# Chunk 1 split ahead of the first keys, and 17 unread products around the first scores

## The diff under test

Chunk 1 is split by GpSimd right after chunk 0. The low halves of the first job's keys go from GpSimd to VectorE (first_keys_low). The low parts of chunk 0 on GpSimd wait for both early multiplies of VectorE. TensorE makes 6 products of the 128x128 identity with itself before the early scores and 11 after them, into a bank that nothing reads before it is overwritten, and does both groups of early transposes before the early values. ScalarE takes the early transposes later among its queries and keys, and makes the second keys before the early splits; VectorE makes both query halves and both key halves before the early splits.

```diff
--- before.py
+++ after.py
@@ -98,6 +98,8 @@
 ADDED = (False, False, True, False, True, False, True)
 
 FILL = (0, 2, 2, 3, 3, 3, 11)
+
+WARM = (6, 11)
 
 LAST = ((0, 0), (1, 0), (0, 1), (1, 1), (2, 0), (2, 1), (3, 0), (3, 1))
 
@@ -693,13 +695,12 @@
         def _(pool):
 
 
-            done = {"chunks": 0, "parts": 0, "keys": 0}
+            done = {"chunks": 0, "parts": 0, "keys": 2}
 
             def keys_low(n, h):
 
                 pool.wait_ge(s_kh, 2 * n + h + 1)
-                if 2 * n + h:
-                    pool.wait_ge(s_kl, 2 * n + h)
+                pool.wait_ge(s_kl, 2 * n + h)
                 pool.wait_ge(s_w, done["chunks"])
                 if done["parts"]:
                     pool.wait_ge(s_part, done["parts"])
@@ -722,7 +723,7 @@
 
             def split_chunk(i):
                 pool.wait_ge(s_raw[i % 2], 16 * (i // 2 + 1))
-                if done["keys"]:
+                if done["keys"] > 2:
                     pool.wait_ge(s_kl, done["keys"])
                 done["chunks"] += 1
                 c = SPLIT_FOR[i]
@@ -735,6 +736,9 @@
                     a, b = CW // 2 * j, CW // 2 * (j + 1)
                     nc.gpsimd.tensor_copy(dst[:, 0, a:b], w_raw[:, i % 2, a:b]).then_inc(s_whi, 1)
                     pool.wait_ge(s_whi, 2 * i + j + 1)
+                if i == 0:
+
+                    pool.wait_ge(s_enm, 2)
                 for j in range(PIECES):
                     a, b = CW // PIECES * j, CW // PIECES * (j + 1)
                     low = nc.gpsimd.tensor_tensor(dst[:, 1, a:b], w_raw[:, i % 2, a:b], dst[:, 0, a:b].bitcast(F32),
@@ -797,8 +801,6 @@
                                     base=0, pattern=[[-1, P]], channel_multiplier=1).then_inc(s_ident, 1)
             masks()
             split_chunk(0)
-            keys_low(0, 0)
-            keys_low(0, 1)
             split_chunk(1)
 
             for c in range(-1, NCHUNK):
@@ -1036,12 +1038,19 @@
                                                     skip_group_check=True)
                     last.then_inc(s_last, 1)
 
+            def warm(n):
+
+                for _ in range(n):
+                    nc.tensor.matmul(bank(1)[:, 0:P], ident[:, :], ident[:, :], start=True, stop=True, skip_group_check=True)
+
+            pe.wait_ge(s_ident, 2)
+            warm(WARM[0])
             early_scores(0)
             early_scores(1)
-            pe.wait_ge(s_ident, 2)
+            warm(WARM[1])
             early_transposes(0)
+            early_transposes(1)
             early_values(0)
-            early_transposes(1)
             early_values(1)
             pe.wait_ge(s_zero, 1)
             for c in range(-1, NCHUNK):
@@ -1195,15 +1204,15 @@
                 act.dma_start(e_cols(k0_raw, g), e_cols(k0T, g)).then_inc(s_ek[g], 16)
             early_exp(0)
             early_exp(1)
-            early_take(0)
             queries_end(0)
             queries_high(0, 0)
-            early_take(1)
+            early_take(0)
             queries_high(0, 1)
             keys_high(0, 0)
+            early_take(1)
+            keys_high(0, 1)
             early_split(0)
             early_split(1)
-            keys_high(0, 1)
             keys_masked(0, 0)
             keys_masked(0, 1)
 
@@ -1320,6 +1329,12 @@
                 nc.vector.scalar_tensor_tensor(q_mask[0:D, h, :], raw(n)[0][0:D, h, BLK:SQ - BLK], SCALE,
                                                q_twice[0:D, h, :].bitcast(F32), ALU.mult, ALU.subtract).then_inc(s_ql, 1)
 
+            def first_keys_low(h):
+
+                dve.wait_ge(s_kh, h + 1)
+                nc.vector.tensor_tensor(k_both[D:P, h, :], raw(0)[1][D:P, h, :], k_both[D:P, h, :].bitcast(F32),
+                                        ALU.subtract).then_inc(s_kl, 1)
+
             def row_max(n, r):
                 dve.wait_ge(s_sc, ROWS * n + max(r, 1) + 1)
                 nc.vector.tensor_reduce(nmax[:, r:r + 1], scored(r), op=ALU.max,
@@ -1441,9 +1456,11 @@
             early_sum(1)
             early_multiply(1)
             queries_low(0, 0)
+            queries_low(0, 1)
+            first_keys_low(0)
+            first_keys_low(1)
             early_split(0)
             early_split(1)
-            queries_low(0, 1)
 
             for place in range(-STEP, STEP * (NCHUNK - 1)):
                 c, i = place // STEP, place % STEP
```

## The computation

```python
scores = scale * np.matmul(q, k.transpose(0, 1, 3, 2))
mask = (pos[:, None] // 64) >= (pos[None, :] // 64)
scores = np.where(mask, scores, -1000000000.0)
scores = scores - np.max(scores, axis=-1, keepdims=True)
attn = np.exp(scores)
attn = attn / (np.sum(attn, axis=-1, keepdims=True) + 1e-09)
attn_out = np.matmul(attn, v)
x = np.ascontiguousarray(attn_out.transpose(0, 2, 1, 3)).reshape(B * S, H * D)
h = x @ moe_w_in
x = (h * (1.0 / (1.0 + np.exp(-h)))) @ moe_w_out
h = x @ moe2_w_in
out = (h * (1.0 / (1.0 + np.exp(-1.702 * h)))) @ moe2_w_out
```

## Where the time went without the edit

| | |
|---|---|
| median of 3 runs | 953.96 us (953.8 to 953.96) |
| profiled execution | 953.47 us, span 951.7 us |
| mean granted TensorE clock | 0.995 |
| TensorE matmul busy | 931.2 us, 98% of the span |
| VectorE busy | 533.1 us, 56% |
| ScalarE busy | 385.4 us, 40% |
| GpSimd busy | 303.7 us, 32% |
| chain that ended last | 90% TensorE, 4% VectorE, 1% each ScalarE, GpSimd and issue |

### Its profile

One profiled execution on the slowest core, in us unless ns is written; L12 is line 12 of the kernel. 1 busy time (PEld: TensorE's weight loads), 2 busy tenths in 40 slices (PEclk: granted clock), 3 DMA queues, 4 the chain that ended last, 5 costly groups with the idle time before them and its releaser, 6 DMA issues.

```text
span 951.7 us, 14423 instructions
## 1 busy us (share of the span) xinstructions
PE 931.2 (98%) x5304; PEld 796.3 (84%) x5304; DVE 533.1 (56%) x1094; ACT 385.4 (40%) x854; POOL 303.7 (32%) x410
## 2 busy tenths in 40 slices
PE   5899999999999999999999999999999999999998
PEld 4788877877778777877788888999999999999997
DVE  4888665765565566655535426454655454744443
ACT  4667544443444344534323323232443233523232
POOL 5998446665453464335717200000000000000000
PEclk7999999999999999999999999999999999999999
DMA  9553785797588863897528986344354434363431
GB/s 243 166 149 126 217 274 154 260 311 241 164 274 273 281 191 100 267 299 234 218 78 302 358 315 221 113 121 121 112 167 131 123 111 128 105 196 105 132 101 67
DMA packets 65190, 179.57 MB, mean 189 GB/s; under 512 B 7136, under 2 KB 8800, under 8 KB 59232
## 3 DMA queue, kind: packets, MB, share of 16 engines
q1 hardware_dynamic: 64688, 177.99, 58.4%
q10 hardware_dynamic: 432, 0.66, 0.2%
HBM read 130.02 MB, written 44.56 MB: 183 GB/s over the span
## 4 chain that ended last, share of the span: by engine, by line
PE 90%; DVE 4%; ACT 1%; POOL 1%; issue 1%; ACTq 0%; POOLq 0%
PE ps_y L958 20%; PE ps_y L1016 12%; PE ps_h L941 7%; PE ps_a L1017 6%; PE ps_h L943 6%; PE ps_h L942 6%; PE ps_a L921 5%; PE ps_a L909 4%; PE ps_a L989 3%; PE ps_a L992 3%; PE ps_a L991 3%; PE ps_h L989 3%; PE ps_h L992 2%; PE ps_h L991 2%; PE ps_a L889 2%; PE ps_a L861 2%
## 5 line engine op out<-in xcount | busy, mean ns | idle before, releaser
L958 PE MATMUL ps_y<-g_hi,w_hl 128*128 128x512 f32 (+1 forms) x640 | 189.2, 378 | 0.1
L1016 PE MATMUL ps_y<-o_hi,w_out 128*128 128x512 f32 x368 | 139.9, 391 | 0.0
L958 PEld LDWEIGHTS ps_y<-g_hi,w_hl 128*128 128x128 f32 x640 | 111.9, 189 | 16.9 <-DVE g_lo L1361 0.6
L1143 ACT ACTIVATE g_f<-ps_h 128x512 f32<-128x512 f32 (+1 forms) x72 | 41.5, 577 | 191.9 <-PE ps_h L943 191.9
L958 PE MATMUL ps_y<-g_lo,w_hl 128*128 128x512 f32 (+1 forms) x320 | 118.5, 370 | 0.0
L1356 DVE SCALAR_TENSOR_TENSOR g_f<-g_f,ps_h 128x512 f32<-128x512 f32 (+1 forms) x72 | 47.3, 657 | 122.5 <-ACT g_f L1143 122.0
L941 PE MATMUL ps_h<-x_hi,w_hl 128*128 128x512 f32 (+1 forms) x288 | 113.5, 394 | 0.9 <-POOL w_hl L740 0.9
L943 PE MATMUL ps_h<-x_lo,w_hl 128*128 128x512 f32 (+1 forms) x288 | 109.5, 380 | 0.0
L942 PE MATMUL ps_h<-x_hi,w_hl 128*128 128x512 f32 (+1 forms) x288 | 109.0, 379 | 0.0
L1017 PE MATMUL ps_a<-o_hi,w_out 128*128 128x256 f32 x368 | 103.0, 280 | 0.0
L1124 ACT ACTIVATE p_sb<-ps_a,nmax 128x512 f32<-128x512 f32 (+4 forms) x128 | 72.4, 573 | 70.5 <-DVE nmax L1325 70.2
(11 more groups left out here) (137 smaller groups left out, 1906.4 us busy)
## 6 DMA issues: line engine op xcount, KB each, us to landing
w_form<-f_split SPq DMA_DIRECT2D x168, 256.0 KB, 2.7
w_hl<-w_split SPq DMA_DIRECT2D x30, 1024.0 KB, 7.5
w_raw<-w_chunks SPq DMA_DIRECT2D x42, 512.0 KB, 5.4
w_split<-w_hl SPq DMA_DIRECT2D x16, 1024.0 KB, 7.8
f_split<-stage SPq DMA_DIRECT2D x24, 512.0 KB, 5.5
o_split<-stage SPq DMA_DIRECT2D x16, 512.0 KB, 4.3
w_out<-o_split SPq DMA_DIRECT2D x16, 512.0 KB, 7.2
k_raw<-kT SPq DMA_DIRECT2D x28, 288.0 KB, 5.9
```

What stands on the lines that cost most here:

```text
L958: last = nc.tensor.matmul(bank_y(t, k), lhs, rhs, start=(part == 0 and f == 0 and (t > 0 or k % 2 == 0)), stop=(part == 2 and f == NF - 1) ...
L1016: nc.tensor.matmul(y_main(k), lhs, rhs[:, h, 0:512], start=begin, stop=end, skip_group_check=True)
```

## Timing with the edit

About level: a run takes 0.24% less time than it did.

Over 13 runs of each, the changed kernel takes 951.43 us (median; 950.27 to 953.55) against 953.96 us (953.71 to 954.87) before: a ratio of 0.9976, 95% interval 0.9968 to 0.9984, so it is faster by 2.5 us between the medians, or by 0.24% as the ratio (which weighs all runs) has it. Its profiled execution has a span of 949.1 us, against 951.7 us. The forecast of 951.6 us was met; where the gain comes from turned out otherwise.

A forecast was written before the change was run, and what follows sets the result against it. No one engine was taken to bound the first 44 us; the chain of waits goes through GpSimd until 43.9 us. GpSimd's 2.4 us, with nothing added for the clock, took 953.96 to 951.6 us, range 949.0 to 954.4.

The forecast's parts named there:

- What bounds the stretch: First 44 us: no one engine bounds; waits go through GpSimd until 43.9 us, so its gain lasts if attention keeps up.
- The source of the gain: GpSimd's early work: two key subtractions, 1.40 us the first, go to VectorE and chunk 1 goes ahead of them.
- The landing of chunk 2: Chunk 2's load, issued 4 us later with the same bytes behind it, was put to land near 23.6 us.
- the cut: GpSimd's chunk 2 starts at 23.6 instead of 26.03 us, held by its load: 2.4 us stays of 4 us.
- The clock and the products: TensorE, 12 to 21.5 us: 17 products fill idle time; perhaps 2 us go, attention follows GpSimd, nothing added to the sum.
- ScalarE standing at the keys: ScalarE's early work: standing for late-landing keys before taking the second transposes eats some of TensorE's perhaps 2 us.
- The other side of the forecast: ScalarE waits for keys, VectorE slows, chunk 2 passes 26 us: all 1 to 2 us later, 955.5 us; slower 0.07.

## Afterwards

### Why the number was right and its named source was not

The change made the kernel 2.5 us faster (951.43 us against 953.96), and 951.6 us had been forecast. The main cause is the new order of TensorE's, ScalarE's and VectorE's early work, not GpSimd's: with these orders alone the kernel took 950.83 us, where the same kernel with the old orders took 953.87 us and the one with the whole change 950.47 us (all three with the fifth job's key and query loads issued earlier, so that a late landing did not mask them). With GpSimd's part alone and the same loads early, on the same chip as the orders alone, it took 953.54 us. By the medians the orders give 3.0 of 3.4 us; by the ratios to the kernel before on each chip they give 2.0 of 3.5 us, so their share is the larger one but its size is uncertain. What the orders do is seen on the engines of the kernel before, first ScalarE, then VectorE:

```profile
17.11 0.67 ACT L1098 ACTIVATE k_both<-k_raw 128x576 fp32r<-128x576 f32 x1
...
19.89 1.72 DVE L1320 SCALAR_TENSOR_TENSOR q_mask<-q_raw,q_twice 64x384 fp32r<-64x384 f32 x1
21.53 0.94 DVE L1325 TENSOR_REDUCE nmax<-ps_a 128x1 f32<-128x576 f32 x2
```

and of the changed kernel:

```profile
13.58 0.68 ACT L1107 ACTIVATE k_both<-k_raw 128x576 fp32r<-128x576 f32 x1 [0.57 <-DMA k_raw<-kT]
...
12.94 1.54 DVE L1329 SCALAR_TENSOR_TENSOR q_mask<-q_raw,q_twice 64x384 fp32r<-64x384 f32 x2
14.51 2.38 DVE L1335 TENSOR_TENSOR k_both<-k_raw,k_both 64x576 fp32r<-64x576 f32 x2
...
18.13 0.94 DVE L1340 TENSOR_REDUCE nmax<-ps_a 128x1 f32<-128x576 f32 x2
```

ScalarE makes the first keys (k_both) at 13.58 instead of 17.11 us, because they no longer stand behind the second early transposes. VectorE makes both query halves (q_mask) from 12.94 us, for the most part in time in which it had nothing to do before; the second one had stood at 19.89 us, for 1.72 us, right ahead of the first row maxima (nmax). These start at 18.13 instead of 21.53 us. Both feeders of TensorE come earlier by this: GpSimd, which waited for those keys, and the attention side. With the orders alone the first keys are made at 14.55 us and the first row maxima start at 19.68 us, so a part of what these rows show is the rest of the change, or when the loads landed.

Point by point:

- **What bounds the stretch.** The prediction held that the chain of waits goes through GpSimd until 43.9 us and that the attention side (the first job's row maxima, exponentials and products) has to keep up. Both held. In the kernel before TensorE stood only 0.93 us for GpSimd at 43.93 us, which is how far the attention side was ahead of it. With GpSimd's part of the change alone chunk 1 was started 4.5 us earlier (16.93 instead of 21.41 us) and the time was 953.54 us, 0.3 us less than without: the chain had moved to VectorE and ScalarE (VectorE's row maxima, behind the key halves it had taken over, started 1.1 us later).
- **The source of the gain.** The prediction gave the gain to the two key subtractions that leave GpSimd and to chunk 1 ahead of them. This step failed. It left out that GpSimd's 5.29 us of standing for ScalarE's keys can also be taken away by making the keys earlier; the change does that too: ScalarE makes them 3.5 us earlier, and with the subtractions put back on GpSimd, in the changed kernel, chunk 1 still started at 17.56 us.
- **The landing of chunk 2.** The prediction first had chunk 2 start 4 us earlier, and then cut this to 2.4 us, because its load would be issued 4 us later with the same bytes behind it and land near 23.6 us. The first figure was right (3.9 us measured) and the cut was wrong. The load was issued at 17.51 us, when the queues had run nearly dry (a DMA share of 0.14 between 17 and 18 us), took 3.8 us instead of 12.5, and landed at 21.3 us, before GpSimd was through with chunk 1. The 12.5 us were for the most part time in a queue, and that time scatters: in six traces in which this load was issued between 11.7 and 12.6 us it landed anywhere from 19.6 to 25.1 us, and in five in which it was issued between 16.8 and 18.0 us, from 20.4 to 21.6 us. The Trainium skill, "DMA: Bandwidth & Descriptors", section on queues, rings and completion order, says that each DMA engine consumes the descriptors of a ring in order, but that a later transfer of the same issuing engine may be complete before an earlier one. The traces agree with both: the load issued at 12.24 us in the changed kernel without chunk 0's wait for VectorE landed at 21.6 us, no earlier than the one issued at 17.51 us, and in the kernel before a load of keys issued behind chunk 2's, at 12.98 us, landed at 23.3 us, ahead of it.
- **What the larger lead came to.** 3.9 us at chunk 2 became 3.06 us behind chunk 3's load (0.87 us of waiting) and 2.5 us by 104 us, where TensorE stood 0.60 us instead of 0.29 for end scores behind the late load of the fifth job's queries, and 0.23 us for VectorE. None of this was in the prediction. That 2.4 us forecast and 2.5 us measured agree is luck: two misses of opposite sign. With the two loads of the fifth job issued 8 places earlier the change is worth 3.4 us.
- **The clock and the products.** The prediction put nothing into its sum for the 17 products, and the sum was right in this: without them the changed kernel took 951.01 us against 951.43, and with the loads early 950.56 against 950.47. But it also held that the time won on TensorE by the products lets the attention side follow GpSimd, and this failed: without the products the first row maxima started at 19.30 us (18.52 with the loads early), against 21.53 in the kernel before, so the new orders are enough. The products do shorten the first four transposes (0.66 instead of 1.12 us). Behind these it depends as much on when the first keys' load lands: the row maxima started at 18.13 us with and 19.30 without the products, and at 19.42 with and 18.52 without where the loads were early. In the changed kernel TensorE still stood 0.95 us for GpSimd at 40.87 us, so more speed on its own side could bring nothing there. In the kernel before, where ScalarE's keys stand behind TensorE's second transposes and GpSimd waits for those keys, the same products brought a lead of 1.46 us at 42 us, which was lost again at the fifth job's queries (953.43 us against 953.96).
- **ScalarE standing at the keys.** The other side of the forecast (955.5 us) lay in ScalarE waiting for the keys with the second transposes behind them. It waited 0.57 us. With the fifth job's loads early it waited 1.63 us in one execution and the row maxima started at 19.42 us; that execution took 950.18 us all the same.

What stays open: which of the three orders, TensorE's, ScalarE's or VectorE's, brings how much, as they were only tried together; how much GpSimd's part adds on top of them (0.4 us by the medians, 1.5 us by ratios with intervals that overlap); whether the products would help the kernel before once its late loads are moved, which was not run; and the worth of chunk 0's wait for VectorE. Without that wait the kernel took 952.56 us, with an interval that overlaps that of the changed kernel, and in its profiled execution 1.3 us went to TensorE's half clock at 41 to 44 us, of which it is not known whether it comes with this kernel or with this execution.

### What to carry to other kernels

When an engine stands idle for a producer, look at what that producer does first: moving the waiting work elsewhere and making the producer earlier take away the same wait, and only the second helps whoever else waits for it. Where two sides meet on an engine, read the last wait for the later side (0.93 us here) as about the most that speeding up that side alone can bring; here GpSimd's part alone brought 0.3 us by the medians, and 0.9 us at 129 us in its profiled execution. Do not add a load's time in a full queue to a later issue time: look at how full the queue will be then (12.5 us became 3.8 us here). A lead won early has to pass every later load whose landing doesn't move with it, so follow the same instruction through both traces (here 3.06 us at 44 us, 2.51 us at 104 us) before you name the loss.

### What the runs showed of the hardware

- **The granted clock in the record and the pace of the matmuls can part.** In the changed kernel without products the granted clock reads 1.00 from 12 to 21.5 us, yet four transposes took 1.12 us and eight end scores 2.14 us, as in the kernel before at a granted 0.50 (1.08 and 2.15 us). TensorE had done nothing between the early scores, which ended near 8.5 us, and these transposes at 11.81 us. With the products in that gap the transposes took 0.66 us. In another execution without products the row read 1.00 as well, and the same end scores took 1.45 us. The Trainium skill, "TensorE: Matmul & The Clock Gate", section on seeing the gate yourself, warns that the recorded clock events have been seen to be unreliable; the trace agrees, so compare the duration of the same matmul before trusting the row.
- **The products did not keep the granted clock up.** In the changed kernel it still read 0.50 from about 13.2 to 16.7 us, after a gap in which TensorE did nothing (12 to 13 us): 3.4 us, instead of the 10.2 us (11.5 to 21.8 us) of the kernel before.
- **A wait of TensorE can cost more than its length.** In two executions the granted clock read 0.50 for 3.4 us right behind a wait: 1.47 us for GpSimd (the value product behind it took 4.11 instead of 2.81 us) and 2.36 us for a late load (eight end scores took 2.18 instead of 1.19 us). Not every such wait did this: after one of 1.88 us for the same load, in the kernel before with the products, it read 1.00 and the end scores took 1.19 us.
- **Early scores.** The 64 first score products took 2.52 to 3.08 us behind the 6 products (five kernels) and 3.55 to 3.68 us without (six).
- **VectorE beside GpSimd.** The same early multiply took 0.69 us with GpSimd idle and 0.90 to 1.05 us beside its subtractions (six kernels), and GpSimd's four subtractions of chunk 0 took 4.31 us beside VectorE's key and query halves, 3.47 us in the kernel before.
